# An attention and gated feed-forward kernel: transposed attention weights kept in DRAM and read back in place of scores

### What does this kernel compute?

```python
# u, v: (4, 3136, 256)   z: (4, 3136, 64)   all float32
scores = (1.0 / S) * np.matmul(z, z.transpose(0, 2, 1))      # symmetric
attn = np.maximum(scores, 0.0) ** 2
x = u * np.matmul(attn, v)
h = np.maximum(x @ w_in, 0.0)                                # d_ff 1024
conv_out[:, s] = sum_k conv_w[k] * hp[:, s + k]              # 3 taps along the sequence, hp is h padded
out = (h * (1.0 / (1.0 + np.exp(-conv_out)))) @ w_out
```

### Which lines change?

All batches are cut 512 x 5, 320, 256. Since the weights are symmetric, a block may use transposed weights of an earlier block of its batch where its keys are that block's queries. `OWNER` gives for each pair of key tiles the block (0 to 6) whose queries these tiles are. A block computes scores for pairs whose owner is block 0, itself or a later block; for pairs owned by the blocks 1 to n-1 it loads 128 x 2 x width weights from DRAM into `attn` (which has four slots instead of three). Block n computed pairs of later owners are transposed by VectorE in 32 x 32 squares into `mirror` and stored, by four transfers a group (of up to four tiles), in rows of the owner's matrix `mirrored`. Block 0 transposes and stores nothing. Per batch, the blocks 0 to 6 compute 13, 13, 11, 9, 7, 5 and 3 of their 13 pairs, and transpose 0, 17, 13, 9, 5, 2 and 0 tiles. Queries stand inside a block in an order that suits the squares; relu of h puts them back.

The square moves: where a pair is computed, ScalarE now writes the relu and then squares both tiles in one in-place ACTIVATE; of these computed pairs VectorE does the rounding to the high part (`cast_attn`), in the first block of a batch only for every third; loaded pairs are still rounded by ScalarE. `x_sb` is gone (x is made in `u_sb`).

```diff
-EVEN, TAPER = (448,) * 7, (512,) * 3 + (448,) * 3 + (256,)
-WIDTHS = EVEN * 3 + TAPER
+SPLIT = (512,) * 5 + (320, 256)
+WIDTHS = SPLIT * BATCHES
...
+ORDER = ((0, 1, 2, 3, 4, 5, 6, 7, 8, 9, 10, 11, 12),
+         (2, 3, 4, 5, 0, 6, 7, 1, 8, 9, 10, 11, 12),
+         (4, 5, 0, 6, 7, 1, 8, 9, 2, 10, 11, 3, 12),
+         (6, 0, 7, 1, 8, 2, 9, 3, 10, 4, 11, 5, 12),
+         (8, 0, 1, 9, 2, 3, 10, 4, 5, 11, 6, 7, 12),
+         (10, 0, 1, 2, 3, 11, 4, 5, 6, 7, 8, 9, 12),
+         (0, 1, 2, 3, 4, 5, 6, 7, 8, 9, 10, 11, 12))
+OWNER = (0, 0, 1, 1, 2, 2, 3, 3, 4, 4, 5, 6, 5)
+def computed(n, p):
+    return OWNER[pair_at(n, p)] >= part_of(n) or OWNER[pair_at(n, p)] == 0
+def turned(n, p):
+    return OWNER[pair_at(n, p)] > part_of(n) > 0
+def squared_by_act(n, p):
+    return computed(n, p) and p < LAST and n * PAIRS + p > 2
+def cast_by_vector(n, p):
+    return squared_by_act(n, p) and (part_of(n) > 0 or p % 3 == 0)
...
 # SyncE
+            def store_mirror(n, p):
+                g, k = group_of(n, p), pair_at(n, p)
+                tiles = group_view(g).shape[2]
+                run = tiles * SQ
+                first, col = STARTS[n], whole(n + OWNER[k] - part_of(n)) if k == LAST else 0
+                sp.wait_ge(mirror_ready, turned_through(n, p))
+                for j in range(stores_in(g)):
+                    rows = mirrored[n + OWNER[k] - part_of(n)][first:first + WIDTHS[n], col + j * run:col + j * run + run]
+                    sp.dma_start(rows.rearrange("(c a) k -> a c k", a=SQ),
+                                 group_view(g)[j * SQ:j * SQ + SQ].rearrange("a c t b -> a c (t b)")
+                                 ).then_inc(mirror_stored[g % 2], 16)
+            def load_mirror(n, p):
...
+                sp.wait_ge(attn_split, n * PAIRS + p - SLOTS + 1)
...
+                rows = mirrored[n][2 * P * k:2 * P * k + 2 * P, cols]
+                sp.dma_start(attn[:, slot(n, p), :, cols], rows.rearrange("(e a) w -> a e w", e=2)
+                             ).then_inc(mirror_loaded[slot(n, p)], 16)
...
 # TensorE
-                    if following:
+                    if following and computed(*following):
                         scores(*following)
...
 # ScalarE
+            def square(n, p):
+                act.wait_ge(relu_ready, scored_through(n, p))
+                a = attn[:, slot(n, p), :, 0:WIDTHS[n]]
+                act.activation(a, a, ACT.Square).then_inc(attn_squared, 1)
...
 # VectorE
+            def cast_attn(n, p):
+                dve.wait_ge(*attn_done(n, p))
+                dve.wait_ge(attn_used, 2 * pair_before(n, p, 3) + 2)
+                at = 2 * part_slot(n, p)
+                dve.tensor_copy(attn_hi[:, at:at + 2, 0:WIDTHS[n]], attn[:, slot(n, p), :, 0:WIDTHS[n]]
+                                ).then_inc(attn_cast, 1)
+            def turn_attn(n, p):
+                g, k = group_of(n, p), pair_at(n, p)
+                dve.wait_ge(*attn_done(n, p))
+                if g > 1:
+                    dve.wait_ge(mirror_stored[g % 2], stored_through(g - 2))
+                rows = UPPER if k == LAST else slice(0, P)
+                for e in members(p):
+                    a = attn[rows, slot(n, p), e]
+                    tile = group_view(g)[rows, :, 0 if k == LAST else (k % 2 * 2 if k < 10 else 0) + e]
+                    done = dve.transpose(tile[:, 0:whole(n) // SQ],
+                                         a[:, 0:whole(n)].rearrange("p (j t b) -> p t j b", j=4, b=SQ))
...
+                    done.then_inc(mirror_ready, 1)
...
+                    if cast_by_vector(*splitting):
+                        cast_attn(*splitting)
+                    if turned(*splitting):
+                        turn_attn(*splitting)
+                    split_attn(*splitting)
```

More of the change, by code:

```diff
@@ L22 @@
 LAST_PITCH = 288
-PER_BATCH = len(EVEN)
+PER_BATCH = len(SPLIT)
 BLOCKS = len(WIDTHS)
@@ L28 @@
 LAST = PAIRS - 1
+SQ = 32
+SLOTS = 4
 CM = MODEL // P
@@ L42 @@
 WIN = CM * FF // RAW
-assert sum(EVEN) == sum(TAPER) == SEQ and WIDTHS[-1] + 2 * HALO <= WIDE <= PITCH and SEQ - (TILES - 1) * P == QK == HALF and TILES % 2 == 1 and VTILES == 2 and TAPS == 3
+assert sum(SPLIT) == SEQ and WIDTHS[-1] + 2 * HALO <= WIDE <= PITCH and SEQ - (TILES - 1) * P == QK == HALF and TILES % 2 == 1 and VTILES == 2 and TAPS == 3
 def z_pairs(k):
@@ L63, with part_of, pair_at, whole @@
 NF, NL = len(FIRST), len(LATER)
-BEFORE_STORE = RING + 4
-ACROSS = NL - 2
+LOADS_AT = -4
 def order_of(b):
     return LATER if b else FIRST
+ORDER = ((0, 1, 2, 3, 4, 5, 6, 7, 8, 9, 10, 11, 12),
[6 rows of a table added]
+assert all(sorted(o) == list(range(PAIRS)) and o[LAST] == LAST for o in ORDER)
+OWNER = (0, 0, 1, 1, 2, 2, 3, 3, 4, 4, 5, 6, 5)
+def part_of(n):
+    return n % PER_BATCH
+def pair_at(n, p):
+    return ORDER[part_of(n)][p]
+def computed(n, p):
[6 more added lines that the diff above has]
+    return squared_by_act(n, p) and (part_of(n) > 0 or p % 3 == 0)
+def whole(n):
+    return WIDTHS[n] // P * P
+def tiles_of(p):
+    return 1 if p == LAST else 2
+STEPS = [(n, p) for n in range(BLOCKS) for p in range(PAIRS)]
+GROUPS = [(n, k) for n in range(BLOCKS)
+          for k in dict.fromkeys(pair_at(n, p) // 2 if pair_at(n, p) < 10 else pair_at(n, p)
+                                 for p in range(PAIRS) if turned(n, p))]
+def group_of(n, p):
+    k = pair_at(n, p)
+    return GROUPS.index((n, k // 2 if k < 10 else k))
+def stores_in(g):
+    return 2 if GROUPS[g][1] == LAST else 4
+def stored_through(g):
+    return 16 * sum(stores_in(i) for i in range(g % 2, g + 1, 2))
+def loads_through(n, p):
+    q = n * PAIRS + p
+    return 16 * sum(2 if STEPS[i][1] == LAST else 1 for i in range(q % SLOTS, q + 1, SLOTS) if not computed(*STEPS[i]))
+def total(n, p, of):
+    return sum(of(*at) for at in STEPS[:n * PAIRS + p + 1])
+def scored_through(n, p):
+    return total(n, p, lambda n, p: computed(n, p) * tiles_of(p))
+def products_through(n, p):
+    return total(n, p, lambda n, p: (computed(n, p) and not squared_by_act(n, p)) * tiles_of(p))
+def squares_through(n, p):
+    return total(n, p, squared_by_act)
+def casts_through(n, p):
+    return total(n, p, cast_by_vector)
+def turned_through(n, p):
+    return total(n, p, lambda n, p: turned(n, p) * tiles_of(p))
+def lasts_through(n):
+    return sum(computed(i, LAST) for i in range(n + 1))
 def place_at(b, g):
@@ L128, with program, sb @@
 WINDOW_AT = 3
+STORE_AT = 8
 BLANKS = 9
+BLANK = 448
 BLANKS_AFTER = 1
-def program(nc, first_all, z_win, z_all, v_all, u_win, conv_w, out):
+def program(nc, first_all, z_win, z_all, v_all, u_win, conv_w, mirrored, out):
     with ExitStack() as ctx:
-        def sb(name, shape, dt=F32):
-            return ctx.enter_context(nc.sbuf_tensor(name, shape, dt, align_bytes=LINE))
+        def sb(name, shape, dt=F32, line=LINE):
+            return ctx.enter_context(nc.sbuf_tensor(name, shape, dt, align_bytes=line))
         def shifted(name, rows, columns):
@@ L196, in program @@
         last_added = sem("last_added")
+        attn_squared = sem("attn_squared")
         attn_rounded = sem("attn_rounded")
+        attn_cast = sem("attn_cast")
+        mirror_ready = sem("mirror_ready")
+        mirror_stored = [sem(f"mirror_stored{i}") for i in range(2)]
+        mirror_loaded = [sem(f"mirror_loaded{i}") for i in range(SLOTS)]
         attn_split = sem("attn_split")
@@ L267, in slot, with part_slot, attn_done, round_done @@
         def slot(n, p):
+            return (n * PAIRS + p) % SLOTS
+        def part_slot(n, p):
             return (n * PAIRS + p) % 3
+        def attn_done(n, p):
+            if not computed(n, p):
+                return mirror_loaded[slot(n, p)], loads_through(n, p)
+            if squared_by_act(n, p):
+                return attn_squared, squares_through(n, p)
+            return attn_ready, products_through(n, p)
+        def round_done(n, p):
+            if cast_by_vector(n, p):
+                return attn_cast, casts_through(n, p)
+            return attn_rounded, n * PAIRS + p + 1 - casts_through(n, p)
+        def scores_taken(n, p):
+            if p == LAST:
+                return last_added, lasts_through(n)
+            if squared_by_act(n, p):
+                return relu_ready, scored_through(n, p)
+            return attn_ready, products_through(n, p)
+        def group_view(g):
+            n, k = GROUPS[g]
+            tiles = 1 if k == LAST else 2 if k > 9 else 4
+            return mirror[:, g % 2, 0:WIDTHS[n] * tiles].rearrange("p (c t b) -> p c t b", t=tiles, b=SQ)
         def in_flight(n, p):
@@ L321, in av_bank, with bank_before @@
             return ps_y if n == 0 else ps_av
[L323 to L329, removed]
+        def bank_before(n, p):
+            at = n * PAIRS + p
+            return next((q for q in STEPS[:at][::-1] if computed(*q) and scores_bank(*q) is scores_bank(n, p)), None)
         def first_due(n, p):
@@ L338, in later_due, with first_loads, later_loads @@
```

(140 more changed lines are left out.)

62 lines of the change are left out of this document (30 added, 32 removed).

### What does the profiler show before the change?

The page is one execution under the profiler, slowest core; times in us unless marked ns, Lnnn a source line. Parts: engine busy times, 40 slices in busy tenths (PEclk is TensorE's granted clock), DMA queues, the critical chain, the costliest instruction groups (busy, mean ns, idle before and its releaser), DMA issues.

```text
span 1584.6 us, 37693 instructions
## 1 busy us (share of the span) xinstructions
PE 1579.9 (100%) x15584; PEld 1559.3 (98%) x15584; DVE 1392.3 (88%) x1959; ACT 1167.4 (74%) x2009; POOL 4.5 (0%) x14
## 2 busy tenths in 40 slices
PE   9999999999999999999999999999999999999999
PEld 8999999999999999999999999999999999999998
DVE  8898888899988888889998888888999888888888
ACT  8777767778776767678776777777877667777777
POOL 0000000000000000000000000000000000000000
PEclk9999999999999999999999999999999999999999
DMA  4100000112000000011210000001210000000000
GB/s 155 46 19 31 13 19 31 53 45 65 20 27 19 31 13 19 30 53 46 66 34 13 19 30 13 19 31 54 64 52 22 12 32 14 19 32 14 17 20 31
DMA packets 29770, 53.16 MB, mean 34 GB/s; under 512 B 2720, under 2 KB 19744, under 8 KB 29600
## 3 DMA queue, kind: packets, MB, share of 16 engines
q1 hardware_dynamic: 29600, 50.76, 9.8%
HBM read 37.89 MB, written 12.85 MB: 32 GB/s over the span
## 4 chain that ended last, share of the span: by engine, by line
PE 99%; DMA 0%; DVE 0%; SPq 0%; ACT 0%; issue 0%
PE ps_av L510 50%; PE ps_h L540 16%; PE ps_y L566 16%; PE ps_s L426 12%; PE ps_y L510 2%; PE ps_y L609 1%; PE ps_s L609 0%; PE ps_y L540 0%; DMA raw<-first_all 0%; PE ps_s L467 0%; PE ps_h L426 0%; PE ps_s L459 0%; PE ps_h L586 0%; PE ps_s L464 0%; PE ps_av L426 0%; PE ps_y L482 0%
## 5 line engine op out<-in xcount | busy, mean ns | idle before, releaser
L697 ACT ACTIVATE attn<-ps_s 128x448 f32<-128x448 f32 (+2 forms) x650 | 318.3, 542 | 374.3 <-PE ps_s L426 371.1
L908 DVE SCALAR_TENSOR_TENSOR attn<-ps_s,attn 128x448 f32<-128x448 f32 (+2 forms) x650 | 374.7, 618 | 120.0 <-ACT attn L697 118.4
L510 PE MATMUL ps_av<-attn_hi,v_lo 64*128 64x448 f32 (+2 forms) x2646 | 440.3, 359 | 0.0
L510 PE MATMUL ps_av<-attn_hi,v_hi 64*128 64x448 f32 (+2 forms) x2646 | 440.1, 359 | 0.1
L510 PE MATMUL ps_av<-attn_lo,v_hi 64*128 64x448 f32 (+2 forms) x2646 | 439.7, 359 | 0.0
L929 DVE TENSOR_TENSOR attn_lo<-attn,attn_hi 128x896 fp32r<-128x896 f32 (+3 forms) x363 | 382.4, 1053 | 55.8 <-ACT attn_hi L706 32.2
L706 ACT ACTIVATE attn_hi<-attn 128x896 fp32r<-128x896 f32 (+3 forms) x363 | 336.0, 926 | 0.9 <-DVE attn L908 0.9
L510 PEld LDWEIGHTS ps_av<-attn_hi,v_hi 64*128 64x128 f32 x2646 | 318.7, 184 | 2.5 <-PE ps_av L510 0.3
L510 PEld LDWEIGHTS ps_av<-attn_lo,v_hi 64*128 64x128 f32 x2646 | 318.8, 184 | 2.3 <-DVE attn_lo L929 0.4
L510 PEld LDWEIGHTS ps_av<-attn_hi,v_lo 64*128 64x128 f32 x2646 | 318.8, 184 | 1.9
L426 PE MATMUL ps_s<-z_mv,z_hi 64*128 64x448 f32 (+2 forms) x1296 | 277.0, 359 | 0.0
(11 more groups left out here) (137 smaller groups left out, 1889.8 us busy)
## 6 DMA issues: line engine op xcount, KB each, us to landing
u_sb<-u_win SPq DMA_DIRECT2D x24, 448.0 KB, 3.8
out<-y_sb SPq DMA_DIRECT2D x21, 448.0 KB, 2.9
raw<-v_all SPq DMA_DIRECT2D x36, 256.0 KB, 2.8
raw<-first_all SPq DMA_DIRECT2D x23, 256.0 KB, 2.7
z_raw<-z_win SPq DMA_DIRECT2D x23, 224.0 KB, 3.8
raw<-z_all SPq DMA_DIRECT2D x9, 256.0 KB, 3.4
u_sb<-u_win SPq DMA_DIRECT2D x3, 512.0 KB, 4.1
out<-y_sb SPq DMA_DIRECT2D x3, 512.0 KB, 2.6
```

The costliest lines, as they stand in the source:

```text
L510: done = mm(av_bank(n)[:, c, 0:WIDTHS[n]], v[rows, j * MODEL + c * P:j * MODEL + (c + 1) * P], a[rows, 2 * slot(n, p) + e, 0:WIDTHS[n]], s ...
L697: act.activation(attn[:, slot(n, p), e, 0:WIDTHS[n]], scores_bank(n, p)[:, e, 0:WIDTHS[n]], ACT.Relu, scale=1.0 / SEQ / SEQ).then_inc(relu ...
L908: dve.scalar_tensor_tensor(a, scores_bank(n, p)[:, e, 0:WIDTHS[n]], 0.0, a, ALU.max, ALU.mult).then_inc(attn_ready, 1)
```

### How fast was the old version?

| | |
|---|---|
| time, median of 3 | 1586.29 us (1586.05 to 1586.31) |
| span of the profiled execution | 1584.6 us |
| TensorE busy | 1579.9 us, 100% |
| VectorE busy | 1392.3 us, 88% |
| ScalarE busy | 1167.4 us, 74% |
| granted TensorE clock | 9 (tenths, 90% or more) in all 40 slices |
| DMA moved | 53.16 MB, mean 34 GB/s |

### Faster or slower?

Change in run time: -2.5%.

The changed kernel took 1546.19 us (median of 4, 1544.96 to 1546.88) against 1586.25 us before: ratio 0.9746, 95% interval 0.9732 to 0.976. It is 40 us faster. The profiled execution has a span of 1545.1 us.

The account below looks back on a forecast made before the run. The prediction took TensorE to bound the kernel: skipped score matmuls save 59 us, which gives 1527 us, and 7 us added for waits makes 1534 us, range 1523 to 1558.

Parts of the forecast that it names:

- The saving: Score matmuls skipped in blocks 2 to 6 of each batch: 14.7 us a batch, 59 us in all, giving 1527 us.
- the 7 us for waits: An allowance of 7 us for waits, added to the 1527 us left after the skipped score matmuls.
- The fear for VectorE in block 1 and ScalarE in block 0: Barely fitting beside PE: VectorE 5.1 us a step, some 0.4 less overlapped, against 5.0; ScalarE 3.0 plus 1.2 against 4.4.
- The rival, that the transposes eat the gain: Transposes of 1.2 us or more, not 0.6, make VectorE overrun PE from block 1: about 1590 us; slower had chance 0.12.

### Why was the prediction right, and 12 us too low?

**The main cause.** The kernel is faster because TensorE, which bounds it, issues 177 of 3927 matmuls a batch fewer, and nothing else took over the path. With all scores computed in the changed kernel (but in its very last block), and cut, squares, casts, transposes and stores as they are, it took 1599.48 us; loading the mirrored weights instead took 1546.19: 53.3 us for skipped score matmuls whose work is 56.9 us by the measured rates. The kernel with all scores computed is 13 us slower than the one before, which is what the new cut and all that comes with it cost; the rest, 40 us, is the gain.

**The saving was sized right, for all two small slips.** The prediction put the skipped matmuls at 14.7 us a batch, 59 us in all. It counted 567 matmuls a block where there are 561 (the half tile at the end has 6 with v, not 12), and divided a window of 390 us, shorter than a batch, by that count: 98 ns for one of 448 columns, where it is 100.0. Both slips make the saving too small, by 0.2 us a batch together: 149 matmuls' worth of 448 columns is 14.9 us. In proportion to columns a batch's matmuls come down from 392.7 to 377.8 us, and the kernel to 1526.6.

**The mis-sized term is the 7 us for waits.** It should have been about 20 us, and part of it was not waits at all. The prediction feared the blocks 0 and 1 and gave the later ones room; block 1 lost under 0.1 us, and the blocks 5 and 6 lost more than block 0:

- Narrow matmuls cost more per column. One of 320 columns takes 73.3 ns and one of 256 takes 58.9, against 71.4 and 57.1 in proportion from 448. With over 500 of each in a batch, and 0.1 ns more for each of 512, that is 2.2 us a batch, between 7 and 8 us in all, as the last batch of before had a 256 block already. The prediction scaled all by columns. The trace of before had such a block and would have shown it. The Trainium skill, in "TensorE: Matmul & The Clock Gate", section "Back-to-back issue gap", gives N/2.4 + 2.5 ns for the gap of an isolated matmul, by estimate 109 ns at 256 columns and 136 at 320, and says that it under-counts a stream of matmuls with their weight loads at small N. Here two matmuls that share the array, each with its weight load, together take 118 and 147 ns, above that formula at both widths; the page has no figure for such a pair.
- Waits of TensorE grew from 0.2 to 2.9 us a batch, 10.6 us more in four batches if all were alike. About 1.2 of the 2.9 are TensorE waiting for itself: a product is issued in two halves, and the second waits by a semaphore for the end of the first. At three places in the blocks 5 and 6 the change had taken away the scores that stood between, and 0.33 to 0.49 us were lost at each. With these three pairs computed again, 72 more matmuls (4.6 us of work) cost nothing: 1546.04 us, and the gaps were gone. So part of the matmuls left out had been free.
- The other large one, 1.2 us, is in the first block of each batch, most of it at the start, where a 512-column block follows a 256-column one and the chain runs through ScalarE and VectorE. TensorE works through most of these 6 us and sits idle only for the last 0.62 us before its row at 762.51. The changed kernel's chain there (start us, us, what):

```profile
756.56 1.06 ACT attn L875
757.62 0.63 ACT g_hi L947
...
758.27 0.66 DVE g_lo L1198
...
759.02 0.82 DVE g_sb L1191
759.84 0.61 DVE attn_hi L1116
...
760.51 1.11 issue
761.62 0.76 DVE u_sb L1161 x2
...
762.51 1.62 PE ps_av L681 x11
```

ScalarE squares and rounds, VectorE splits, gates and casts in turn, and the multiplication by u, for which TensorE waits, comes only then. No run changed this place, so that the order of work there is the reason was read from the chain and not tried.

With 7.7 us for the narrow matmuls and 10.6 for the waits this comes to 1526.6 + 7.7 + 10.6 = 1544.9 us. That it lies 1.3 us from the measured time is in part luck: the waits were measured in the second batch and multiplied by four, while the first batch of the profiled execution also holds about 2 us in which 512-column matmuls followed one another at 116.7 ns instead of 114.4, without a wait, for a reason that no run shows.

**The fear for VectorE in block 1 and ScalarE in block 0.** The prediction held that both fit, barely. The sizes were right (cast 688 ns against an estimated 0.7 us, transpose 689 against 0.6), and block 1 had more room than forecast: VectorE was busy 53.83 of its 61.00 us, where the prediction had it busy for 4.7 of the 5.0 us of each pair's step. ScalarE was busy 49.15 of 53.70 us in block 0. The rival, that the transposes eat the gain, fell twice: one tile takes 0.69 us and not 1.2, and with nearly all of the transposing left out, 85 us of VectorE's work, the kernel took 1544.41 us, and its second and third batch took 382.9 us each, as in the changed kernel. That a cast is this short agrees with the Trainium skill, "VectorE: DVE Perf Modes", section "The perf-mode tier table", which has a float32 copy at twice the rate of an operation with two tensor inputs; here 1024 elements took 688 ns in the cast and 1216 in the subtraction.

**The cut was not priced by itself.** Put alone into the kernel before, it took 1613.81 us, 27 us more. There VectorE, which makes the products, is busy 40.90 of 43.20 us in a 256 block and TensorE waits for it. The change also moves the square to ScalarE and gives VectorE a cast in its place; with that, but all scores computed, VectorE was busy 36.90 of 41.10 us in the same block, and the kernel took 14.3 us less than the one with the cut alone, some 3 of it from its last block, which still loaded. That the move is what makes the narrow blocks affordable is the likely reading, but no run tried the move alone; slots, order of the pairs and transposes differ between these two kernels as well. The prediction asked only whether VectorE and ScalarE fit after the move, not what the cut cost.

**The traffic** of 91 MB more (53.16 to 144.05 MB) went by unseen: DMA took 31.6% of its engines' time, and has 0% of the chain.

### What carries over to other kernels?

When work is taken from the engine that bounds a kernel, look at what stood around each piece: matmuls that seemed to be work were also the filler between two halves that wait for each other, and there leaving them out gained nothing. Price a new cut by itself, block by block and for each engine, with the rate of the narrow shapes from the trace and not in proportion to columns. Where VectorE is nearly as full as TensorE, look in the same way at what the new cut asks of VectorE.

### What did the runs show of the hardware?

Fp32r matmuls of 64 rows that share the array in pairs follow one another at 58.9, 73.3, 100.0 and 114.4 ns for 256, 320, 448 and 512 columns. In some stretches of 50 to 185 us those of 512 columns take 116.7 ns at the same granted clock of 1.00: from 171.5 to 284.4 us in the changed kernel, and in three stretches of the kernel with the cut alone; the cause is open. A second half that waits by semaphore for TensorE's own first half, with nothing between, costs 0.33 to 0.49 us; with six other matmuls between, those came at 0.03 and 0.08 us. A VectorE transpose of 32x32 squares over 128x512 float32 takes 689 ns, as long as an operation on two tensors of that size (684 for the multiplication by u). DMA packets went from 29770 to 198147, half of them under 512 B, and the matmuls of 512 columns have the same median distance, 114.4 ns, as in the kernel with the cut alone, which moves 53.16 MB.
